# Hard-routed experts: second matrices fetched in order of token count and split inside the token loop

### What is the reference?

```python
q_s = softmax(q, axis=-1); k_s = softmax(k, axis=2)          # 8 x 8 x 576 x 64
x = q_s @ (k_s^T @ v)                                        # to 4608 x 512
# soft experts: 4 slots for each of 8 experts
logits = x @ phi; d = softmax(logits, 0); c = softmax(logits, 1)
slot_in = d.T @ x
slot_out[e] = relu(slot_in[e] @ w1[e]) @ w2[e]
x = c @ slot_out
# hard experts (their matrices are v1, v2 in the kernel)
e_idx = argmax(x @ w_gate, 1); gate_w = softmax(x @ w_gate)[e_idx]
eom = sigmoid(x @ w_output_gate)
out[mask_e] = gate_w * eom[:, e] * (relu(x[mask_e] @ v1[e]) @ v2[e])
```

### What was edited?

Experts are ranked by their token count (`key`, `ahead`, `rank`, `order_f`), and the tiles are laid out in that order; a tile's place in the order is its slot, and `tile_x` holds its expert. The k-th v2 is fetched by the register `order_i[k]`, so slot k holds the expert of rank k. Only slot 0 is loaded and split ahead of the loop; the others are loaded, scaled and split inside it, at places fixed by `BEGIN`. A tile waits for as many slots as `slots_before` says. The first 23 sure tiles come first, the uncertain ones later, and the loop is written out. The w1, w2 and v1 buffers and the order of their loads change, the soft experts run one after another, and the one-hot of rows moves from VectorE to GpSimd.

```diff
+        SURE = 23
+        PLACES = [(t, False) for t in range(SURE)]
+        for g in range(TILES - NT):
+            PLACES += [(NT + g, True)] + [(SURE + 2 * g + i, False) for i in (0, 1) if SURE + 2 * g + i < NT]
+        def slots_before(p):
+            t, u = PLACES[p]
+            return E if u else min(E, t * P * E // N + 1)
+        BEGIN = {k: 3 * k - 4 for k in range(1, E)}
+        def begun(q, after):
+            return [k for k in range(1, E) if BEGIN[k] + after == q]
...
+            def load_v2(k):
+                dst, both = home("v2", k)
+                e = sp.value_load(order_i[0:1, k:k + 1], min_val=0, max_val=E - 1)
+                for u in (0, 1):
+                    load_half(dst, v2, e, u, both[u][0])
...
+            sp.wait_ge(order_ready, 1)
+            sp.wait_ge(slot_o_done, 6)
             load_v2(0)
+            sp.wait_ge(slot_o_done, 7)
+            load_v1(5)
+            sp.wait_ge(slot_o_done, 8)
+            load_v1(6)
+            sp.wait_ge(g_parts_done, 2)
+            load_v1(7)
+            sp.wait_ge(g_parts_done, 10)
+            load_v2(1)
+            sp.wait_ge(w_split, 2)
             load_v2(2)
+            sp.wait_ge(w_split, 4)
             load_v2(3)
...
             for p in range(TILES):
+                for u in (0, 1):
+                    for k in begun(p, 4 + u):
+                        w_low(k, u)
                 store(p, p % 2)
                 if p + 8 < TILES:
                     gather(p + 8)
...
+            for p in range(TILES):
+                relu(p, p % 2, p % 3, p >= 3)
+                for u in (0, 1):
+                    for k in begun(p - 2, 3 + u):
+                        w_hi(k, u)
+                        w_raw(k, u)
...
+            for p in range(TILES):
+                if not unsure(p):
+                    turn_and_take(p + 4)
                 if p + 2 < TILES:
                     low(p + 2, p % 2, (p + 2) % 3)
...
+                for k in begun(p, 0):
+                    w_max(k, 0)
+                for k in begun(p, 1):
+                    w_max(k, 1)
+                    w_join(k)
+                for k in begun(p, 2):
+                    w_scale(k)
+                    w_back(k)
+                finish(p)
...
-            pe.wait_ge(w_split, 2 * E)
...
+                if p >= 2:
+                    pe.wait_ge(y_scaled, p - 1)
+                new = p == 0 or slots_before(p) > slots_before(p - 1)
+                if new:
+                    pe.wait_ge(w_split, 2 * slots_before(p) - 1)
```

More of the change, by code:

```diff
@@ L145, in vision_block_kernel @@
         k_top = work[:, 0:4 * HG * D].rearrange("p (h n) -> p h n", h=HG)
-        g_parts = [work[:, n * F:(n + 1) * F] for n in (0, 1)]
+        PARTS_AT = 6 * BW + D + WORDS
+        g_parts = [big[:, PARTS_AT + n * F:PARTS_AT + (n + 1) * F] for n in (0, 1)]
+        in_slot = work[:, 1152:1152 + TILES * E].rearrange("p (t e) -> p t e", e=E)
         G4 = NT // 4
@@ L152, in vision_block_kernel @@
         onehot = work[:, at + 6 * TE:at + 6 * TE + TE // 2].bitcast(F16).rearrange("p (t e) -> p t e", e=E)
+        SORT_AT = 1152 + TILES * E
+        ahead, ahead_tiles = [split_ct[:, P + n * E * E:P + (n + 1) * E * E].rearrange("p (a b) -> p a b", a=E) for n in (0, 1)]
+        ordered, hot = [work[:, SORT_AT + n * E * E:SORT_AT + (n + 1) * E * E].rearrange("p (a b) -> p a b", a=E) for n in (0, 1)]
+        key, rank, order_f, slot_g = [work[:, SORT_AT + 2 * E * E + n * E:SORT_AT + 2 * E * E + (n + 1) * E] for n in range(4)]
+        tile_s = work[:, SORT_AT + 2 * E * E + 4 * E:SORT_AT + 2 * E * E + 4 * E + TILES]
+        tile_x, order_i = [side[:, a:a + n].bitcast(I32) for a, n in ((960, TILES), (960 + TILES, E))]
         count = side[:, 0:TE].rearrange("p (t e) -> p t e", e=E)
@@ L329, in vision_block_kernel @@
-        loaded = {b: [sem(f"{b}_loaded{u}") for u in (0, 1)] if any(w == "v2" for w, _ in ws) else [sem(f"{b}_loaded")]
-                  for b, ws in HELD.items()}
-        def held(w, n):
+        sort_step = sem("sort_step")
+        order_ready = sem("order_ready")
+        row_hot_done = sem("row_hot_done")
+        wtop_joined = sem("wtop_joined")
+        unscaled = sem("unscaled")
+        PLACE = dict(b5=big_5, b6=big_6, b7=big_7, ra=ring_a, rb=ring_b, kv0=in_kv0, kv1=in_kv1, iq=in_q, ie=in_e, g=kvg[:, :])
@@ new lines, in vision_block_kernel @@
+        HALVES = [("w1", 4), ("w2", 2)] + [(w, n) for w in ("v1", "v2") for n in range(E)]
+        HELD = dict(
+            b5=(("w1", 4), ("v1", 3)),
+            b6=(("w1", 0), ("w1", 5), ("v1", 2), ("v2", 5)),
+            b7=(("w2", 0), ("w1", 6), ("v1", 4), ("v2", 1), ("v2", 3), ("v2", 6)),
+            ra=(("w1", 1), ("w2", 5), ("v2", 0), ("v2", 2), ("v2", 4), ("v2", 7)),
+            rb=(("w2", 1), ("w2", 6), ("v1", 5)),
+            kv0=(("w1", 2), ("w1", 7)),
+            kv1=(("w1", 3), ("w2", 7), ("v1", 6)),
+            iq=(("w2", 2), ("v1", 0), ("v1", 7)),
+            ie=(("w2", 3), ("v1", 1)),
+            g=(("w2", 4),))
@@ L334, in held, with home @@
+        loaded = {b: [sem(f"{b}_loaded{u}") for u in ((0, 1) if set(ws) & set(HALVES) else (0,))] for b, ws in HELD.items()}
+        def home(w, n):
             for b, ws in HELD.items():
                 if (w, n) in ws:
[L336 to L343, removed]
+                    till = ws[:ws.index((w, n)) + 1]
+                    both = [(loaded[b][0], 16 * len(till))]
+                    if (w, n) in HALVES:
+                        both.append((loaded[b][1], 16 * len([x for x in till if x in HALVES])))
+                    return PLACE[b], both
@@ L345, in vision_block_kernel, with unsure @@
+        RAW = [home("v2", k)[0] for k in range(E)]
         block = ctx.enter_context(nc.Block())
+        SURE = 23
+        PLACES = [(t, False) for t in range(SURE)]
+        for g in range(TILES - NT):
+            PLACES += [(NT + g, True)] + [(SURE + 2 * g + i, False) for i in (0, 1) if SURE + 2 * g + i < NT]
         def tile_at(p):
-            g, i = divmod(p, 6)
-            return NT + g if i == 5 else 5 * g + i
+            return PLACES[p][0]
+        def unsure(p):
+            return p < TILES and PLACES[p][1]
@@ L448, in _ @@
-            sp.wait_ge(slot_o_done, 1)
+            load_w2(4)
+            sp.wait_ge(slot_in_done, 1)
+            load_w1_half(4, 0)
+            sp.wait_ge(slot_h_done, 1)
+            load_w1(5)
+            sp.wait_ge(slot_h_done, 2)
+            load_w2(5)
+            sp.wait_ge(slot_o_done, 1)
+            load_w1(6)
+            sp.wait_ge(slot_o_done, 2)
+            load_w2(6)
+            sp.wait_ge(slot_h_done, 3)
+            load_w1(7)
+            sp.wait_ge(slot_h_done, 4)
+            load_w2(7)
@@ new lines, in _ @@
+            sp.wait_ge(slot_o_done, 3)
+            load_v1(0)
+            sp.wait_ge(slot_o_done, 4)
+            load_v1(1)
+            sp.wait_ge(slot_h_done, 6)
+            load_v1(2)
+            load_v1(3)
+            sp.wait_ge(slot_h_done, 7)
+            load_v1(4)
+            sp.wait_ge(order_ready, 1)
+            sp.wait_ge(slot_o_done, 6)
+            load_v2(0)
+            sp.wait_ge(slot_o_done, 7)
+            load_v1(5)
+            sp.wait_ge(slot_o_done, 8)
+            load_v1(6)
@@ L545, in c_low, with w_low, row_hots @@
                 pool.tensor_tensor(rows16[:, :, NS:2 * NS], logit, rows16[:, :, 0:NS], ALU.subtract).then_inc(c_lo_done, 1)
[L547 to L554, removed]
+            def w_low(k, u):
+                pool.wait_ge(w_raw_scaled, 2 * k + u + 1)
+                hi, lo = [w_pair[:, k, m, 4 * u:4 * u + 4].rearrange("p j n -> p (j n)") for m in (0, 1)]
+                pool.tensor_tensor(lo, RAW[k][:, u * HALF:(u + 1) * HALF], hi, ALU.subtract).then_inc(w_split, 1)
+            def row_hots(k):
+                n, part = k % 2, slice(k * TC, (k + 1) * TC)
+                if k == 0:
+                    pool.wait_ge(pos_placed, 2)
+                    pool.wait_ge(c_lo_done, 1)
+                if k >= 2:
+                    pool.wait_ge(token_found, k - 1)
+                for t in range(TC):
+                    last = pool.tensor_scalar(row_hot[n][:, t, :], steps_f[:, :], at_row[:, k * TC + t:k * TC + t + 1], None, ALU.is_equal)
+                last.then_inc(row_hot_done, 1)
             c_shift()
-            w_low(0)
             c_norm()
-            w_low(1)
-            w_low(2)
             c_low()
[L562 to L566, removed]
+            for k in range(4):
+                row_hots(k)
             pool.wait_ge(table_written, 16)
@@ L587, in _ @@
             pool.wait_ge(rows_cleared, 1)
-            for p in range(8):
+            for p in range(5):
+                gather(p)
+            w_low(0, 0)
+            w_low(0, 1)
+            for p in range(5, 8):
                 gather(p)
             for p in range(TILES):
+                for u in (0, 1):
+                    for k in begun(p, 4 + u):
+                        w_low(k, u)
```

(227 more changed lines are left out.)

542 lines of the change are left out of this document (172 added, 370 removed).

### What does the profiler show before the change?

The page is one execution under the profiler, slowest core; times in us unless marked ns, Lnnn a source line. Parts: engine busy times, 40 slices in busy tenths (PEclk is TensorE's granted clock), DMA queues, the critical chain, the costliest instruction groups (busy, mean ns, idle before and its releaser), DMA issues.

```text
span 537.6 us, 12335 instructions
## 1 busy us (share of the span) xinstructions
PE 434.4 (81%) x4516; PEld 256.2 (48%) x4517; DVE 298.1 (55%) x515; ACT 220.7 (41%) x328; POOL 228.3 (42%) x145
## 2 busy tenths in 40 slices
PE   0579998998787445557688499999999999999992
PEld 0457776777455324452223254545445454545441
DVE  5887989971265733179387653544435443545330
ACT  0465767764415879484623231222113122222210
POOL 2565656533010769965600324433534443444121
PEclk9997999998979769666899989999999999999998
DMA  9898798699699999999595001111111111111111
GB/s 296 327 373 314 271 390 289 223 393 384 206 367 387 378 398 336 384 355 356 194 355 213 6 5 62 43 43 40 62 42 43 56 48 43 42 44 59 40 41 39
DMA packets 45001, 106.78 MB, mean 199 GB/s; under 512 B 4704, under 2 KB 5792, under 8 KB 44960
## 3 DMA queue, kind: packets, MB, share of 16 engines
q1 hardware_dynamic: 38032, 95.43, 48.0%
q0 software_dynamic: 4816, 10.06, 5.7%
q10 hardware_dynamic: 2112, 0.71, 0.6%
HBM read 96.25 MB, written 11.88 MB: 201 GB/s over the span
## 4 chain that ended last, share of the span: by engine, by line
PE 61%; DMA 13%; DVE 9%; issue 5%; ACT 5%; POOL 4%; SPq 1%; POOLq 0%; ACTq 0%; DVEq 0%
PE banks L1834 35%; DMA big<-in_q 6%; PE banks L1439 4%; DMA big<-in_moe_w 4%; PE banks L1825 4%; PE banks L1473 3%; DMA ring<-in_moe_w 2%; POOL big L554 2%; ACT big L719 2%; PE banks L1692 2%; PE banks L1488 2%; PE banks L1516 2%; POOL big L522 2%; PE banks L1636 1%; DMA kvg<-in_moe_w 1%
## 5 line engine op out<-in xcount | busy, mean ns | idle before, releaser
L1834 PE MATMUL banks<-big,work 128*128 x864 | 193.5, 379 | 3.6 <-issue 2.4
L1834 PEld LDWEIGHTS banks<-big,work 128*128 128x128 f16 x864 | 83.0, 98 | 96.9 <-issue 5.6
L901 ACT ACTIVATE work<-banks 128x512 f16<-128x512 f32 x86 | 46.2, 597 | 167.5 <-PE banks L1825 130.3
L1365 DVE TENSOR_SCALAR ring<-banks,tok,unscale 128x512 f32<-128x512 f32 x43 | 34.8, 810 | 113.8 <-PE banks L1834 105.4
L582 POOL DMA_INDIRECT out<-ring,token_of x43 | 43.5, 1012 | 126.2 <-DVE ring L1347 74.2
L574 POOL DMA_INDIRECT tok<-token_rows,token_of x43 | 44.0, 1023 | 38.7 <-DVE token_of L1249 24.5
L1357 DVE SCALAR_TENSOR_TENSOR work<-banks,work 128x512 f16<-128x512 f32 x86 | 55.1, 683 | 1.1 <-ACT work L901 1.0
L522 POOL TENSOR_TENSOR big<-big 128x1152 f32<-128x1152 f32 x16 | 33.6, 2118 | 31.3 <-DVE big L962 31.3
L1439 PE MATMUL banks<-big 64*64 64x128 f32 x1152 | 38.7, 282 | 9.9 <-ACT big L605 6.0
L515 POOL TENSOR_TENSOR big<-big 128x2304 f32<-128x2304 f32 x8 | 32.4, 4052 | 27.1 <-DVE big L943 27.1
L1439 PEld LDWEIGHTS banks<-big 64*64 64x64 f32 x1152 | 34.1, 139 | 14.3 <-issue 7.1
(11 more groups left out here) (222 smaller groups left out, 647.3 us busy)
## 6 DMA issues: line engine op xcount, KB each, us to landing
ring<-in_moe_w SPq DMA_DIRECT2D x20, 1024.0 KB, 8.4
big<-in_moe_w SPq DMA_DIRECT2D x9, 2048.0 KB, 11.6
big<-in_moe_w SPq DMA_DIRECT2D x10, 1024.0 KB, 12.9
big<-in_k SPq DMA_DIRECT2D x8, 1152.0 KB, 5.8
big<-in_q SPq DMA_DIRECT2D x8, 1152.0 KB, 12.3
big<-in_v SPq DMA_DIRECT2D x8, 1152.0 KB, 9.3
ring<-in_moe_w SPq DMA_DIRECT2D x4, 2048.0 KB, 14.5
kvg<-in_moe_w SPq DMA_DIRECT2D x4, 1024.0 KB, 7.3
```

Of the source, the lines that this page charges most:

```text
L901: act.activation(h_hi[m][:, b * 512:(b + 1) * 512], psum[2 * n + b], ACT.Relu).then_inc(h_hi_ready, 1)
L1365: dve.tensor_scalar(y_out[n], psum[4 + n], srt[:, ds(t, 1), NS], unscale[:, ds(ev, 1)], ALU.mult, ALU.mult).then_inc(y_scaled, 1)
L1834: last = pe.matmul(psum[4 + n], h[m][:, j * P:(j + 1) * P], w_pair[:, ds(ev, 1), w, j, :].rearrange("p o n -> p (o n)"), start=j == 0 and ...
```

### How fast was the old version?

| what | value |
|---|---|
| measured runs | 537.8 us median, 536.71 to 539.52 |
| span of the profiled execution | 537.6 us (no other time is given for it) |
| PE / DVE / ACT / POOL busy | 434.4 / 298.1 / 220.7 / 228.3 us |
| bytes moved by DMA | 106.78 MB |
| first matmul of the token loop | 308.72 us |

### What was predicted before the run?

Weight transfers bound the kernel until about 300 us, then TensorE in the token loop. From 537.8 us, minus 36 us of earlier start plus 3 us of waits, gave 505 us, range 490 to 522.

### Did it help?

The edit cost 6.1% of the run time.

The kernel became slower: 572.4 us median of 5 runs (564.78 to 573.22) against 537.8 us, a ratio of 1.061 with a 95% interval of 1.0566 to 1.0655. The prediction was 505 us. The profiled execution is the quickest of the five, 564.78 us with a span of 562.9 us, so the trace carries 25 of the 35 us.

What follows compares the result with a forecast made beforehand.

Steps and rivals of the forecast that it cites:

- 36 us of earlier start: Ahead of the token loop: the loop starts 36 us earlier, taken below the some 41 us that transfers would allow.
- 3 us of waits in the loop: In the token loop: the moved matrix work should be hidden, with 3 us allowed for waits.
- some 14 us of 17: In the loop: GpSimd's subtractions, stores and gathers fill some 14 us of each place of about 17 us.
- VectorE's maxima beside it: In the loop: each moved matrix costs VectorE two maxima, each in three places of about 17 us.
- moving 14.7 MB of loads away: Stage before the loop: seven of eight second matrices leave it, about 41 us of transfer at 356 GB/s.
- the gates' logits 25 us earlier: Ahead of the loop: with soft experts run one after the other, the logits come an estimated 25 us earlier.
- a string of work on VectorE alone: Behind the logits: places, sort, one-hots, eight maxima and eight g remainders of 1.29 us each become the limit.
- The way to a slower time that was named: In the loop: VectorE lags TensorE, 2 us in all 43 places; sort eats earlier start; about 545 us; slower 0.04.

### Why was the prediction wrong?

**Main cause.** The fourteen subtractions of 4.07 us on GpSimd that split the second matrices were moved from the stage ahead of the token loop into it, and there they hold TensorE up in two ways. With only 64 of 2048 columns of them done, and nothing else changed, the kernel took 540.21 us instead of 572.4 (538.3 for the kernel before on that chip), and the loop, counted from the second tile, 220.7 us instead of 251.1 (217.2 before). This is the number that makes the change slower; without it the kernel would be about even.

**The sum that failed.** The prediction was 36 us of earlier start and 3 us of waits in the loop. In the traces the second tile's second matmuls came 8.6 us earlier (311.8 against 320.4 us), and the loop behind them took 33.9 us more: 537.6 - 8.6 + 33.9 = 562.9 us. Both terms were wrong, the waits by the most.

**First way: VectorE stands still beside them.** The prediction counted each engine's work per place ("some 14 us of 17" for GpSimd, VectorE's maxima beside it), found that each fits, and allowed 3 us for waits. That step failed. The work did fit: GpSimd was busy 31.26 us of 50 at 350 to 400 us. But fitting is not the question when one engine's operation stops another's: the join of a matrix's two half maxima, one column wide, took 3.63 us in the median instead of 0.16 because it ran while GpSimd subtracted, and TensorE's in-order stream had the matmul that needs it in front of the next tile. The places are fixed by the program: matrix k's join and matrix k-1's first subtraction are both placed at the same tile, and six of the seven met. Giving the join a form that does not wait (a tensor_reduce over the two columns) took the loop from 251.1 to 240.6 us and the time to 561.17 us. The Trainium skill, "SBUF — State Buffer", section "Who interferes with whom", says that a VectorE instruction with two SBUF inputs contends with a GpSimd instruction that reads SBUF, that a copy can where it runs in a two-port mode, and that tensor_reduce on trn2 never does. The traces agree: 3.63 us for the tensor_tensor, up to 7.98 us for the copy (whose mode no trace shows), 155 ns for the tensor_reduce.

**Second way: what waits for the subtractions themselves.** Three operations of VectorE were seen held, in one run or another: the join, the unscaling factor behind it, and the copy of a tile's gathered rows. With all three in other forms VectorE stood still nowhere (155, 158 and 276 ns), and the loop still took 240.0 us. Of the 19.3 us that this is above the run with short subtractions, 1.9 belong to the start (the second tile at a lower clock). The others were seen to lie at two late loads, whose buffer is freed only when a split ends (a load was issued at 339.24 us, right behind the subtraction, and landed at 346.4), at the last split before the first uncertain tile, and at tiles run at a lower granted clock after such a wait (6.5 us for 24 matmuls at 0.82, instead of 5.34 at 1.00). That GpSimd's time causes them is shown by the run that cuts it; the division among them is read from one trace each.

**The earlier start: right in kind, given back later.** The prediction took 36 us of earlier start from moving 14.7 MB of loads away, with the gates' logits 25 us earlier. The logits came 37.8 us earlier (199.6 against 237.4 us) and the places of the tokens 39.0 us. Up to the known places the windows moved 338 GB/s over 253.2 us before and 343 GB/s over 214.2 us after, 85.6 and 73.5 MB; by estimate the 12.1 MB fewer are 35 us at that rate, so the loads were worth about what they were said to be. No run undid the loads alone. But the stretch behind was taken to be as long as before, and it became 97.6 instead of 67.2 us. The prediction took the limit there to be a string of work on VectorE alone; VectorE was busy 56.11 us of the 97.6. It did not cost the row one-hots that the diff moves to GpSimd (36 operations, 23.4 us in a row against four of 1.35 us on VectorE), nor see that slot 0's maximum and ScalarE passes now lie inside this chain (4.4 and 8 us), nor that a copy of gathered rows would be held 7.99 us beside slot 0's two subtractions. With the one-hots put back on VectorE the stretch was 90.2 us and the time 562.95 us; with the three held forms replaced as well it was 87.9 us. The last 20.7 us above the stretch before are read from the chain of waits and were not tried alone.

**The way to a slower time that was named** (VectorE with GpSimd beside it falling behind by 2 us in all 43 places, 545 us) had the right pair of engines and the wrong shape: it was not a backlog over all places but a standstill at the few places where a join meets a subtraction. Its sum does not come out either: 2 us in 43 places are 86 us, which with the earlier start eaten up gives about 624 us and not 545. A slower time was given a chance of 0.04.

**What stays open.** The profiled execution is 6.5 to 8.4 us quicker than the other four of the kernel after (564.78 us against 571.3 to 573.22), and no trace of those exists; its mean granted clock is 0.918, theirs 0.898 to 0.905. In the traces of the kernels that share all code up to the known places, that moment lay between 214.2 and 223.0 us, and the granted clock up to it was 0.97 in the earliest and 0.92 in the latest; so 39.0 us is the most that the places came earlier, 30.2 us the least. So the 25 us of the trace are placed by stretch; that the rest of the medians' difference lies ahead of the known places is likely and not shown.

### What carries over to other kernels?

Before work is moved beside another engine's work, look not only at whether each engine's sum fits, but at which of its operations can be stopped by the other, however small, and whether one of them stands in front of TensorE in program order. A wait of this kind shows as a long duration of a small operation and not as an idle time: compare mean and minimum of the same instruction across stages. And when a stage is made shorter by removing loads, cost the chain behind it again from the new diff; here it took back 30.4 of 39.0 us in the profiled execution.

### What did the runs show of the hardware?

- Beside a two-input GpSimd operation of 4.07 us, VectorE's tensor_tensor and scalar_tensor_tensor of one column with both inputs in SBUF took 3.63 and 4.76 us in the median, and an f16 copy in SBUF 7.98 us over two such operations in a row (in the kernel after; the scalar_tensor_tensor in the run with the join alone freed). The one-column operations ended 0.03 us after the subtraction and the copies 0.06 us after it, at every such place. A tensor_reduce did not wait, neither over two columns (155 ns, six times beside a subtraction) nor as a copy of 128 columns (at most 289 ns, 15 times).
- Freed at one operation, VectorE stood still at the next of the kind: its busy time in the loop rose from 147.62 to 161.99 us when the join was freed, and fell to 126.81 us with all three; the loop took 240.6 and 240.0 us in these last two.
- The held scalar_tensor_tensor (with the join alone freed) began 0.66 us ahead of the subtraction by the records, while GpSimd still issued a gather; why it did not finish in that time is not explained.
